# Two more semaphores and two early stores in batch 0's seam, a copy moved on ScalarE, and weight sums moved to steps 217 to 225

**Profiler page.** One profiled execution on the slowest core, in us unless ns is written; L12 is line 12 of the kernel. 1 busy time (PEld: TensorE's weight loads), 2 busy tenths in 40 slices (PEclk: granted clock), 3 DMA queues, 4 the chain that ended last, 5 costly groups with the idle time before them and its releaser, 6 DMA issues.

```text
span 2293.2 us, 30895 instructions
## 1 busy us (share of the span) xinstructions
PE 2273.8 (99%) x10573; PEld 1884.0 (82%) x10573; DVE 1607.5 (70%) x2592; ACT 1266.4 (55%) x2371; POOL 76.7 (3%) x137
## 2 busy tenths in 40 slices
PE   9999999999999999999999999999999999999999
PEld 6788888888888788888888888888888888888887
DVE  5657656765576457777668877777777777777776
ACT  5656655655565446666655555555555555555554
POOL 3100100000000100000000000000000000000000
PEclk9999999999999999999999999999999999999999
DMA  9734443433242310000013101001001011011000
GB/s 292 210 99 131 123 136 111 132 114 97 84 134 86 109 52 10 19 1 19 19 44 132 51 1 37 28 10 37 19 19 37 1 37 37 1 37 35 3 19 19
DMA packets 89452, 148.26 MB, mean 65 GB/s; under 512 B 10172, under 2 KB 39580, under 8 KB 89296
## 3 DMA queue, kind: packets, MB, share of 16 engines
q1 hardware_dynamic: 80864, 131.98, 17.7%
q0 software_dynamic: 8432, 14.31, 2.4%
HBM read 99.58 MB, written 46.66 MB: 64 GB/s over the span
## 4 chain that ended last, share of the span: by engine, by line
PE 94%; DVE 2%; ACT 2%; issue 1%; DMA 1%; POOL 0%; SPq 0%; DVEq 0%; ACTq 0%
PE psum L1796 30%; PE psum L1798 30%; PE psum L1797 30%; PE psum L1926 2%; DVE g_full L1498 1%; PE psum L1817 1%; ACT g_hi L959 0%; ACT prod L1094 0%; PE psum L1805 0%; PE psum L1856 0%; PE psum L1846 0%; DMA a_raw<-m_weights 0%; DVE psum L1485 0%; ACT e_full L959 0%; PE psum L1831 0%
## 5 line engine op out<-in xcount | busy, mean ns | idle before, releaser
L1514 DVE SCALAR_TENSOR_TENSOR prod<-psum,act_out 128x512 f32<-128x512 f32 (+1 forms) x256 | 172.6, 674 | 276.8 <-ACT act_out L1109 275.7
L959 ACT ACTIVATE g_hi<-g_full 128x512 fp32r<-128x512 f32 x392 | 247.2, 631 | 168.4 <-DVE g_full L1498 79.1
L1109 ACT ACTIVATE act_out<-psum 128x512 f32<-128x512 f32 (+1 forms) x256 | 149.6, 584 | 299.4 <-PE psum L1798 297.4
L1796 PE MATMUL psum<-g_hi,m_hi 128*128 128x512 f32 (+1 forms) x768 | 305.4, 398 | 6.8 <-DVE z_raw L1527 5.6
L1343 DVE TENSOR_TENSOR g_lo<-g_full,g_hi 128x512 fp32r<-128x512 f32 x392 | 268.4, 685 | 56.4 <-ACT g_hi L959 52.4
L1798 PE MATMUL psum<-g_hi,m_lo 128*128 128x512 f32 (+1 forms) x768 | 297.1, 387 | 0.0
L1797 PE MATMUL psum<-g_lo,m_hi 128*128 128x512 f32 (+1 forms) x768 | 295.7, 385 | 0.0
L1796 PE MATMUL psum<-g_hi,m_out 128*128 128x512 f32 (+1 forms) x576 | 221.9, 385 | 0.4 <-DVE g_lo L1343 0.4
L1797 PE MATMUL psum<-g_lo,m_out 128*128 128x512 f32 (+1 forms) x576 | 221.6, 385 | 0.0
L1798 PE MATMUL psum<-g_hi,m_out 128*128 128x512 f32 (+1 forms) x576 | 221.5, 385 | 0.0
L1796 PE MATMUL psum<-zq_hi,s_hi 128*128 128x512 f32 x528 | 205.7, 390 | 0.2 <-DVE prod L1548 0.2
(11 more groups left out here) (168 smaller groups left out, 4596.0 us busy)
## 6 DMA issues: line engine op xcount, KB each, us to landing
filt_in<-filt SPq DMA_DIRECT2D x36, 512.0 KB, 4.0
zq_raw<-z_scratch SPq DMA_DIRECT2D x44, 256.0 KB, 3.5
x_in<-x SPq DMA_DIRECT2D x48, 192.0 KB, 3.2
A_scratch<-a_out SPq DMA_DIRECT2D x48, 192.0 KB, 2.2
a_in<-A_scratch SPq DMA_DIRECT2D x36, 256.0 KB, 3.8
B_scratch<-b_out SPq DMA_DIRECT2D x36, 256.0 KB, 2.6
b_in<-B_scratch SPq DMA_DIRECT2D x96, 96.0 KB, 2.7
z_scratch<-z_raw SPq DMA_DIRECT2D x15, 512.0 KB, 4.2
```

Of the source, the lines that this page charges most:

```text
L959: return nc.scalar.activation(dst, src, ACT.Copy)
L1109: nc.scalar.activation(act_out[n % 2][:, 0:w], psum[:, n % 3, 0:w], ACT.Relu).then_inc(relu_done, 1)
L1514: nc.vector.scalar_tensor_tensor(out=prod[n % 2][:, 0:w], in0=psum[:, n % 3, 0:w], scalar=0.0, in1=act_out[n % 2][:, 0:w], op0=ALU.max, op ...
L1796: nc.tensor.matmul(dst, wh, vh, start=start, stop=False, skip_group_check=True)
```

**Timings so far.**

| | before |
|---|---|
| median of 3 runs | 2295.36 us (2293.54 to 2295.84) |
| profiled execution | 2294.98 us, span 2293.2 us |
| PE busy | 2273.8 us, 99% |
| DVE busy | 1607.5 us, 70% |
| ACT busy | 1266.4 us, 55% |
| chain that ended last | PE 94%, DVE 2%, ACT 2%, issue 1%, DMA 1% |

**Reference program.**

```python
# x: (4, 3008, 256); filt: (1505, 256); w_in 256x2048, w_out 2048x256
X = np.fft.rfft(x, axis=1)
y = np.fft.irfft(X * F, n=3008, axis=1)        # F = filt_r + 1j * filt_i
x = y.reshape(12032, 256)
h = np.maximum(x @ w_in, 0.0)
x = (h * h) @ w_out                            # first block
g, val = x @ w_gate, x @ w_val                 # 256x1536 each
out = (g / (1 + np.exp(-g)) * val) @ w_out2    # second block
```

**Change tried.** Six semaphores instead of four count the stores of batch 0's pieces. The loads of pieces 7 and 8 are issued after the last store instead of before it. ACT's copy of the fourth block of A (`copy_a(FRONT1 - 1)`) comes behind the two copies `high_v0`. The sums over the two chunks of weights start in steps 217 and 222 instead of 210 and 216, their loads staying in steps 206 and 207.

```diff
+        HERE_SEMS = 6
-        b0_here_stored = [sem(f"b0_here_stored{k}") for k in range(4)]
+        b0_here_stored = [sem(f"b0_here_stored{k}") for k in range(HERE_SEMS)]
-        A1_LOAD, SUM1_AT, T1_AT, SPLIT1_AT = 206, [210, 216], 230, 232
+        A1_LOAD, SUM1_AT, T1_AT, SPLIT1_AT = 206, [217, 222], 230, 232
             def store_b0_here(u):
-                  .then_inc(b0_here_stored[u % 4], 16)
+                  .then_inc(b0_here_stored[u % HERE_SEMS], 16)
             def load_b0(u):
-                sp.wait_ge(b0_here_stored[u % 4], 16 * (u // 4 + 1))
+                sp.wait_ge(b0_here_stored[u % HERE_SEMS], 16 * (u // HERE_SEMS + 1))
             for u in range(UPS):
                 store_b0_here(u)
-                if u >= 3:
+                if 3 <= u < UPS - 2:
                     load_b0(u - 3)
-            for u in range(UPS - 3, UPS):
+            for u in range(UPS - 5, UPS):
                 load_b0(u)
             def copy_b0(u):
-                    act.wait_ge(b0_here_stored[u % 4], 16)
+                    act.wait_ge(b0_here_stored[(u - B0_RING) % HERE_SEMS], 16)
             def high_w_in(k):
                     act.wait_ge(b0_wide_stored, 16 * 4)
-                    for h in range(4):
-                        act.wait_ge(b0_here_stored[h], 16 * 2)
+                    for u in range(4, B0_RING):
+                        act.wait_ge(b0_here_stored[u % HERE_SEMS], 16 * (u // HERE_SEMS + 1))
-            copy_a(FRONT1 - 1)
             for c in range(CH):
                 high_v0(c)
+            copy_a(FRONT1 - 1)
```

**Outcome.** Change in run time: -0.25%.

| | before | after |
|---|---|---|
| median | 2295.36 us (9 runs, 2293.45 to 2297.41) | 2289.97 us (9 runs, 2287.59 to 2290.80) |
| ratio to before | | 0.9975, 95% interval 0.9966 to 0.9984 |
| span of the profiled execution | 2293.2 us | 2289.0 us |

What follows compares the result with a forecast made beforehand. PE is busy 99% of the span, so only its standstills count. The stall's -7.6 us and the moved copy's +2.0 us sum to -5.6 us, 2289.8 us, 8 times in 10 between 2287.6 and 2292.0 us.

Steps and rivals of the forecast that it cites:

- The gain: At 765 us: PE's 5.6 us wait and about nine half-clock matmuls, some 2 us, go; 7.6 us less.
- In their new steps the sums cost nothing: Steps 217 and 222: the sums find DVE idle for over 1 us in each and cost nothing.
- The cost of the moved copy: Seam, 51 to 76 us: copy and loads 2.6 us later; ACT, DVE, then PE wait about 2 us more.
- the other place: At 765 us: after its wait PE runs about nine matmuls at 0.43 instead of 0.23 us, some 2 us more.
- The early stores: Seam: store 11 no longer goes after load 7; about 0.5 us at stage four's start, no help against the weight wait.
- The strongest way to miss: Late weight load costs 3 us or more, B lands late near 765 us; 2292.5 us; within 0.2% had chance 0.28.

Runs made afterwards that it cites:

- the late store: The changed kernel with SP issuing the fourth store of A after the loads of x and of the weights for step 4; 2287.02 us.

**Why the prediction was right.**

It forecast 2289.8 us and 5.6 us of gain; the kernel took 2289.97 us, 5.4 us less. The main cause is the stall near 765 us. DVE ran the first weight sum in step 210, four transfers of 512 KB had been issued only in steps 206 and 207, and DVE waited 6.8 us for them. Behind that wait, in DVE's order, stood the copy of the finished output tile, and PE waited 5.6 us for it. With the sums alone moved to steps 217 and 222 the kernel took 2287.56 us against 2294.56, 7.0 us less.

**The gain, forecast at 7.6 us: 5.6 of standstill and 2 of half clock.** Right. In the traces it is 7.9 us, 5.8 and 2.1, and the spans of the nine kernels with moved sums give 7.7 to 7.8 us. The clock's share has to be in it: nine matmuls at 0.43 us follow the standstill before, none after. The page "TensorE: Matmul & The Clock Gate" of the Trainium skill tells of this pattern in the section "HAM oscillation — how this bites in real kernels": a kernel's wait for data lets the clock fall, and the work behind it starts slow. The trace agrees, with 0.66 granted over those 10 us. All but the copy's move together gave 8.2 us in the measured times. That the cost was the order on DVE and not the wait was shown by moving the first sums by one step only, to 211, where they stand behind the tile's copy: DVE still waited 3.2 us, PE not at all, and the kernel took 2287.84 us, 7.8 us less than before. In their new steps the sums cost nothing, as forecast: no wait of PE stands in the trace from 740 to 810 us.

**The cost of the moved copy, forecast at 2 us net.** The mechanism was right, the size was too small. The prediction had the copy start 2.6 us later, SP's fourth store of A wait for it, the weight load behind that store come late, and PE wait 2 us more for what hangs on it. PE stood still for 1.85 us more. The way there was rougher than that match: the copy came 3.4 us later (65.28 against 61.87 us), 0.3 us because stage four started later and 3.1 us because it had to wait for the end of the second copy `high_v0`, where the prediction had counted to its start; and the weights, issued 3.4 us later, were there only 2.2 us later (74.21 against 72.00 us). What was left out is what the prediction had counted in the other place: after that wait PE ran eight matmuls at half clock, 1.55 us. From the start of stage four on, the trace's cost is 3.5 us, in the changed kernel and with the copy's move alone; the copy's move alone cost 2.9 us in the measured times (2297.49 against 2294.56). With four matmuls of no use put into PE's wait the clock stayed at 1.00 in the 6 us where the changed kernel has 0.72. Issuing the fourth store of A behind the loads, with the copy left where the change put it, took the loss away: 2287.02 us, 8.6 us less than before. So ScalarE's order was harmless, and the in-order SP made it dear.

**The early stores, forecast at 0.5 us and no help.** Right, as far as the runs can tell. Alone they gave 2295.40 against 2294.56 us, no difference. The start of stage four hangs on transfers whose landing scatters by more than the half microsecond in question, and in the trace of that run a start 0.3 us earlier was followed by a new wait of 0.68 us near 75 us, as the weights landed no sooner.

**The strongest way to miss, 2.5 us of gain left.** (From 2295.36 us that is 2292.9 us, not the 2292.5 that the prediction names.) Half of it came: the late load cost 3.5 us in the trace and 2.9 us in the measured times. The other half did not: pieces of B that are loaded beside the 2 MB of weights landed in time without the stall, and PE was busy 10.00 of 10.00 us there.

That the forecast met the result to 0.2 us is partly luck. The forecast of the copy's cost was about 1 to 1.5 us too small and that of the gain 0.1 to 0.6 us too small, and the two errors pull in opposite directions; and the medians of the kernel before alone, measured three times with the experiments, lie 1.0 us apart.

**What to carry to other kernels.**

Read a wait by what stands behind it in the same engine's order: 3.2 us of DVE waiting cost nothing once the copy that PE needed was ahead of it, and 6.8 us cost 7.9 when it was behind. Look for the same on the queue that issues transfers: a store that waits for a copy holds up every load behind it, and here a copy of 0.6 us, moved behind two others, cost the kernel 2.9 us. And add to a standstill of TensorE of a microsecond or two the matmuls at half clock that can follow it, here 1.55 us behind a standstill of 1.85 us.

**What the runs showed of the hardware that was not expected.**

In the changed kernel the clock did not fall while PE stood still. PE took up work at 77.22 us, after two waits of 1.30 and 1.85 us, and the first slow matmul began at 78.69 us; until then six matmuls of 256 columns and three of 512 had followed each other at the full pace. Nor does a standstill of a given length settle it. With 1.5 us at the start of stage four (the sums moved alone) the clock was 0.51 from 66 to 72 us, with 1.0 us (the sums in step 211) it was 0.50 from 65 to 70 us, and with 1.2 us (the late store) it stayed at 1.00. The slow matmuls follow each other at 0.43 us and the fast ones at 0.23 us; these are the two levels of 1.2 and 2.4 GHz.
